# Softmax denominators of an attention stage: key tiles added in pairs on GpSimd before TensorE sums them

## What was changed

POOL adds the probabilities of a batch's two key tiles, one addition of 128x384 for each half of the queries, into a ring of four `pairs` buffers (in space that the weights of the feed-forward layer use later). TensorE's `summed` now takes only these pair sums, with 192 columns in each of the four column groups, and comes at the end of the batch, behind all of `weighted`. ACT copies the sums out in four pieces of 64x192, and DVE's `head_sum` is gone. The order of the work of head n - 1 within head n is another on ACT and on DVE: `reciprocals` comes after `exps(n, 5)`, DVE's `reciprocal` after `row_max(n + 1, 5)`, and `head_result` after `max_to_rows`.

```diff
+            def pair(n, b):
+                first = UNITS * n + BATCH * b
+                for half in range(2):
+                    if first >= 2 * BATCH:
+                        pool.wait_ge(batch_done, first - BATCH)
+                    pool.wait_ge(probs_ready, first + 3 + half)
+                    nc.gpsimd.tensor_tensor(pairs[:, (first // 2 + half) % 4], probs[:, (first + half) % HELD, 0:HALF],
+                                            probs[:, (first + 2 + half) % HELD, 0:HALF], ALU.add)\
+                        .then_inc(pair_ready, 1)
             for n in range(HEADS):
-                refine(n)
-                x_low(n)
+                pair(n, 0)
+                if n:
+                    refine(n - 1)
+                pair(n, 1)
+                if n:
+                    x_low(n - 1)
+                pair(n, 2)
+            refine(HEADS - 1)
+            x_low(HEADS - 1)
...
-                def summed(i, half):
-                    mm(psum[group(2 * i + half), 6, 0:HALF], ones_t[:],
-                       probs[:, (first + 2 * i + half) % HELD, 0:HALF], start=(b == 0), stop=(b == J // 2 - 1))
+                def summed(g):
+                    part, half = divmod(g, 2)
+                    cols = slice(part * QUARTER, (part + 1) * QUARTER)
+                    return mm(psum[group(g), 6, cols], ones_t[:], pairs[:, (first // 2 + half) % 4, cols],
+                              start=(b == 0), stop=(b == J // 2 - 1))
                 pe.wait_ge(probs_ready, first + 2)
                 for g in range(4):
                     weighted(0, g)
-                for half in range(2):
-                    summed(0, half)
                 pe.wait_ge(probs_ready, first + 4)
-                for half in range(2):
-                    summed(1, half)
+                for g in range(4):
+                    weighted(1, g)
                 if between is not None:
                     between()
+                if b == 0 and n:
+                    pe.wait_ge(shift_ready, 4 * n)
+                pe.wait_ge(pair_ready, first // 2 + 2)
                 for g in range(4):
-                    weighted(1, g).then_inc(batch_done, 1)
+                    summed(g).then_inc(batch_done, 1)
...
-            def sums_out(n):
+            def sums_out(n, part):
+                if part == 0:
+                    act.wait_ge(batch_done, UNITS * (n + 1))
+                    if n:
+                        act.wait_ge(off_ready, n)
+                src, cols = ((slice(0, D), slice(0, QUARTER)), (slice(D, P), slice(QUARTER, HALF)))[part]
+                for rows in (slice(0, D), slice(D, P)):
+                    copy(less_sum[rows, cols], psum[src, 6, cols], ACT.Copy, scale=-1.0, bias=-1e-9)\
+                        .then_inc(shift_ready, 1)
...
             def head(n):                       # ACT
                 if n:
-                    sums_out(n - 1)
+                    values_out(n - 1)
                 exps(n, 3)
                 if n:
-                    values_out(n - 1)
+                    sums_out(n - 1, 0)
                 exps(n, 4)
                 if n:
+                    sums_out(n - 1, 1)
+                exps(n, 5)
+                if n:
                     reciprocals(n - 1)
-                exps(n, 5)
...
             def head(n):                       # DVE
                 if after:
                     row_max(n + 1, 2)
-                if n:
-                    head_sum(n - 1)
                 if later:
                     clusters(n + 2)
                 if after:
                     row_max(n + 1, 3)
-                if n:
-                    reciprocal(n - 1)
                 if after:
                     row_max(n + 1, 4)
                     row_max(n + 1, 5)
...
                 if n:
-                    head_result(n - 1)
+                    reciprocal(n - 1)
                 if after:
                     max_to_rows(n + 1, f"max {n + 1}", 0, J)
+                if n:
+                    head_result(n - 1)
```

More of the change, by code:

```diff
@@ L90, in clustered_attention_ffn_moe @@
     HALF = S // 2
+    QUARTER = HALF // 2
     FGR = FF // GROUP
@@ L176, in clustered_attention_ffn_moe @@
         up_lo = alloc(ctx, "up_lo", [P, RING, DC, GROUP], F32R)
+        lend = ExitStack()
+        alloc(lend, "first_groups", [P, (RING - 2) * GP * DM], F32)
+        pairs = alloc(lend, "pairs", [P, 4, HALF], F32)
+        lend.close()
+        assert 4 * HALF <= 2 * GP * DM
         down_hi = alloc(ctx, "down_hi", [P, RING, GP, DM], F32R)
@@ L294, in clustered_attention_ffn_moe @@
         shift_ready = sem("shift_ready")
-        sum_ready = sem("sum_ready")
+        pair_ready = sem("pair_ready")
         log_ready = sem("log_ready")
@@ L903, in batch @@
                         pe.wait_ge(v_out, n)
-                        pe.wait_ge(sum_ready, n)
                 def weighted(i, g):
@@ L1303, in exps @@
                          scale=float(D) ** -0.5).then_inc(probs_ready, 1)
-            def sums_out(n):
-                act.wait_ge(batch_done, UNITS * (n + 1))
-                if n:
-                    act.wait_ge(near_ready, n)
-                for rows, partner in ((slice(0, D), slice(D, P)), (slice(D, P), slice(0, D))):
-                    copy(shifted[rows], psum[partner, 6, 0:HALF], ACT.Copy, scale=-1.0, bias=-1e-9)\
+            def sums_out(n, part):
[6 more added lines that the diff above has]
+                    copy(less_sum[rows, cols], psum[src, 6, cols], ACT.Copy, scale=-1.0, bias=-1e-9)\
                         .then_inc(shift_ready, 1)
             def values_out(n):
+                act.wait_ge(batch_done, UNITS * (n + 1))
                 if n:
@@ L1320, in reciprocals @@
             def reciprocals(n):
-                act.wait_ge(sum_ready, n + 1)
+                act.wait_ge(shift_ready, 4 * (n + 1))
+                if n:
+                    act.wait_ge(near_ready, n)
                 copy(shifted[:], less_sum[:], ACT.Ln, scale=-1.0).then_inc(log_ready, 1)
@@ L1418, in _ @@
                 head(n)
-            sums_out(HEADS - 1)
             values_out(HEADS - 1)
+            for part in range(2):
+                sums_out(HEADS - 1, part)
             reciprocals(HEADS - 1)
@@ L1646, in max_to_rows @@
                 dve.sem_inc(max_rows, 1)
[L1648 to L1652, removed]
             def reciprocal(n):
@@ L1736, in _ @@
                 head(n)
-            head_sum(HEADS - 1)
             def take_y(first, group, halves=None):
```

## What the kernel has to compute

```python
def _attn_ref(q, k, v, centroids):            # q, k, v: 2 x 8 x 768 x 64
    ...
    scores = scale * np.matmul(q, k.transpose(0, 1, 3, 2))
    scores = np.where(mask, scores, -1000000000.0)
    scores = scores - np.max(scores, axis=-1, keepdims=True)
    attn = np.exp(scores)
    attn = attn / (np.sum(attn, axis=-1, keepdims=True) + 1e-09)
    return np.matmul(attn, v).astype(np.float32)
```

## Where the time went without the edit

| what | value |
|---|---|
| median of 3 runs | 892.79 us (889.96 to 893.12) |
| the profiled execution: its time, its span | 893.76 us, 892.0 us |
| PE busy over the span | 870.7 us (98%) |
| DVE, ACT, POOL busy over the span | 494.3, 423.3, 120.8 us |
| from 180 to 220 us, inside the attention stage: PE, DVE, ACT, POOL busy | 40.00, 31.56, 30.83, 5.81 us |
| mean granted TensorE clock | 0.992 |
| chain that ended last: PE, ACT, DVE | 95%, 2%, 2% |
| share of that chain of `weighted` (L909) and `summed` (L913) | 7%, 3% |

### One profiled run, no edit

How to read it: one execution, slowest core, us unless ns; L and a number is a source line. 1 busy time by engine, 2 the same in 40 slices (tenths; PEclk the granted TensorE clock), 3 DMA queues, 4 the chain that set the end, 5 groups by cost and what they waited for, 6 DMA issues and landing times.

```text
span 892.0 us, 13732 instructions
## 1 busy us (share of the span) xinstructions
PE 870.7 (98%) x5091; PEld 673.0 (75%) x5091; DVE 494.3 (55%) x901; ACT 423.3 (47%) x741; POOL 120.8 (14%) x133
## 2 busy tenths in 40 slices
PE   5899999999999999999999999999999999999995
PEld 2565656556557888878887888888888888888885
DVE  6677878787644543646355546644534353534363
ACT  5577777777674222452244423343424242433350
POOL 4011111111111000003200230500000000005062
PEclk9999999999999999999999998999999999999998
DMA  5143544455464332324342361745254443527473
GB/s 129 37 116 108 165 120 116 117 160 155 150 199 145 118 102 91 115 95 154 130 141 94 107 217 48 222 144 182 97 184 142 165 150 120 176 94 272 159 238 147
DMA packets 80215, 125.42 MB, mean 141 GB/s; under 512 B 9018, under 2 KB 43834, under 8 KB 80160
## 3 DMA queue, kind: packets, MB, share of 16 engines
q1 hardware_dynamic: 75232, 110.38, 39.2%
q0 software_dynamic: 4928, 14.35, 4.5%
HBM read 89.12 MB, written 29.39 MB: 133 GB/s over the span
## 4 chain that ended last, share of the span: by engine, by line
PE 95%; ACT 2%; DVE 2%; issue 1%; POOL 0%; DMA 0%; POOLq 0%; ACTq 0%; DVEq 0%; SPq 0%
PE psum L1006 11%; PE psum L1007 11%; PE psum L1008 11%; PE psum L1021 10%; PE psum L1022 10%; PE psum L1023 10%; PE psum L909 7%; PE psum L870 5%; PE psum L891 4%; PE psum L892 4%; PE psum L913 3%; PE psum L1019 2%; PE psum L1018 2%; PE psum L830 2%; PE psum L1205 1%; PE psum L932 1%
## 5 line engine op out<-in xcount | busy, mean ns | idle before, releaser
L1021 PE MATMUL psum<-down_hi,hid_hi 128*128 128x512 f32 x384 | 151.2, 394 | 0.4 <-DVE hid_lo L1939 0.4
L1022 PE MATMUL psum<-down_lo,hid_hi 128*128 128x512 f32 x384 | 150.0, 391 | 0.0
L1023 PE MATMUL psum<-down_hi,hid_lo 128*128 128x512 f32 x384 | 149.9, 390 | 0.0
L1633 DVE TENSOR_REDUCE neg_max<-psum 128x1 f32<-128x768 f32 x96 | 91.3, 956 | 50.2 <-PE psum L870 50.1
L1512 ACT ACTIVATE hid_hi<-psum 128x448 fp32r<-128x448 f32 x64 | 34.8, 543 | 173.5 <-PE psum L1008 173.5
L1674 DVE TENSOR_TENSOR up_lo<-raw,up_hi 128x1024 fp32r<-128x1024 f32 x56 | 68.5, 1224 | 61.7 <-ACT down_hi L1348 61.7
L1999 DVE SCALAR_TENSOR_TENSOR hid_lo<-psum,hid_hi 128x384 fp32r<-128x384 f32 x64 | 35.6, 557 | 111.5 <-ACT hid_hi L1512 111.4
L1302 ACT ACTIVATE probs<-psum 128x384 f32<-128x384 f32 x192 | 86.5, 487 | 17.2 <-PE psum L892 16.2
L1007 PE MATMUL psum<-sx_lo,up_hi 128*128 128x448 f32 x256 | 93.6, 366 | 0.0
L1006 PE MATMUL psum<-sx_hi,up_hi 128*128 128x448 f32 x256 | 93.6, 366 | 0.0
L1008 PE MATMUL psum<-sx_hi,up_lo 128*128 128x448 f32 x256 | 93.5, 365 | 0.0
(11 more groups left out here) (238 smaller groups left out, 1453.5 us busy)
## 6 DMA issues: line engine op xcount, KB each, us to landing
raw<-in_moe_w SPq DMA_DIRECT2D x64, 512.0 KB, 4.3
raw<-in_moe_w_in SPq DMA_DIRECT2D x24, 512.0 KB, 3.6
raw<-in_moe_w_out SPq DMA_DIRECT2D x24, 512.0 KB, 5.1
slot_x<-zeros SPq DMA_DIRECT2D x7, 1024.0 KB, 6.1
slot_rows<-slot_x SPq DMA_DIRECT2D x8, 768.0 KB, 6.7
raw_q<-in_q SPq DMA_DIRECT2D x30, 192.0 KB, 3.3
raw_k<-in_k SPq DMA_DIRECT2D x30, 192.0 KB, 3.7
slot_y<-y_sb SPq DMA_DIRECT2D x7, 768.0 KB, 3.6
```

Source lines behind the costliest of these rows:

```text
L1021: mm(dst, hid_hi[:, held, cols], down_hi[:, slot, f % GP], start=(f == 0), stop=False)
L1022: mm(dst, hid_hi[:, held, cols], down_lo[:, slot, f % GP], start=False, stop=False)
L1023: return mm(dst, hid_lo[:, held, cols], down_hi[:, slot, f % GP], start=False, stop=(f == pieces - 1))
L1633: dv.tensor_reduce(neg_max[:, m % 2, i:i + 1], psum[:, held:held + 2, 0:HALF], AX.XY, ALU.max, negate=True)\
```

## Measured

The kernel now needs 0.98% more time.

The changed kernel takes 900.93 us (median of 4 runs, 899.38 to 901.97); the kernel before took 892.87 us beside it. The ratio is 1.0098, 95% interval 1.0082 to 1.0114: slower by about 8 us.

What follows compares the result with a forecast made beforehand. TensorE was taken to bound the attention stage. From 892.8 us, 15.4 gained by half-width sums and 13.3 given back in waits made 890.7, stated as 890.5 us, 8 times in 10 between 880 and 896.

Steps and rivals of the forecast that it cites:

- sums with half the columns: TensorE's sums of a batch: 0.64 us of its queue become about 0.32; over 48 batches 15.4 us gained.
- TensorE's waits under the new order of DVE's work: Attention heads: exponential of unit 10 ends late, turned unit 13 waits about 0.95 us in each of 14 heads, 13.3 us lost.
- nothing for POOL's additions: POOL, nearly free: six additions a head, 1.12 us each; pair sums ready with half a microsecond to spare, no cost entered.
- TensorE bounds the stage: Attention stage: TensorE busy all 40 us from 180 to 220 us, other engines at most 32; what leaves its queue is gained.
- 14 waits of the forecast: TensorE's turned unit 13 standing about 0.95 us for its bank, once in each of 14 heads: 13.3 us given back.
- The slow side: Attention stage: each wait passes 1.3 us (18.2) and pair sums come 0.1 us late in each batch (4.8): 900.4 us.

## Review

### Why the prediction was wrong

The forecast was 890.5 us, in a range of 880 to 896; the kernel took 900.93, against 892.87 before. The sum was a gain of 15.4 us from sums with half the columns, less 13.3 us for TensorE's waits under the new order of DVE's work, and nothing for POOL's additions.

**The main cause of the slowdown is the new order on DVE: `head_result` behind `max_to_rows`.** The changed kernel with this put back (and DVE's `reciprocal` moved ahead of the last row maximum, out of its way) took 884.56 us, 16.4 less; the kernel before with only this order changed took 901.31 us against 891.88. In the changed kernel DVE stood idle for 0.21 us between `reciprocal` and `max_to_rows`, so it is `head_result` that counts. The path: `max_to_rows` takes 0.95 us on DVE, the result `head_x` comes behind it, ACT takes its high part `head_hi` in order ahead of the exponentials of units 10 and 11, and TensorE's turned scores of unit 13 wait for the bank that the exponential of unit 10 frees. In the changed kernel they wait for `probs` 15 times, 14.7 us in all; with the order put back, once, 1.2 us.

Point by point:

- That TensorE bounds the stage, and that the sums with half the columns give back half of 0.64 us in each batch: right. Two groups of sums take 0.33 us in the trace.
- That the new order makes TensorE stand about 0.95 us in each head: right in mechanism and nearly in size. Between kernels that differ in this order alone, a head takes 15.37 and 14.35 us: 1.02 us. Over the 12 heads from 1 to 13 that is 12.2 us, where 0.95 a head had been put. From the start of `max_to_rows` in head 13 to the feed-forward layer the same two kernels take 36.4 and 32.2 us, another 4.2. Two of the 14 waits of the forecast lie in that stretch, 1.9 us; the other 2.3 us were not in it. The rows show them: the wait in head 14 was 1.48 us long, a pair sum behind it came 1.19 us late, and the last exponentials were waited for 1.41 us in place of 0.71. So the term of 13.3 us measured 16.4.
- That POOL's additions cost nothing, because POOL is nearly free: this is the step that failed. The term for the order was 3.1 us short, and the rest of the 10.4 us by which the forecast was off, about 7, had no term at all. The prediction looked only at whether the pair sums would be ready, and in the middle heads they were: from 60 to 225 us TensorE never waits for one. With the same additions on other data, read by nobody, the kernel before took 904.86 us against 891.88; with additions of one column, 893.42 against 893.19. Long additions on POOL and DVE's operations on two SBUF tensors hold each other up, and TensorE then waits for row maxima.
- How much of that the changed kernel itself pays is bounded, not isolated: no run had its new order without its additions, and none separates them from ACT's new order and its four shorter copies of the sums. With the result put back first, the change gained 7.3 us where the sums alone should give 15.4, so 8.1 us are missing. The starts of `max_to_rows` in head 1 and head 13 say where. Between them a head takes 14.35 us, where 15.07 less three batches of 0.32 would be 14.11: 0.24 in each of 12 heads, 2.9 us; 3.6 us in the last stretch (32.2 us against 30.9 less seven batches of 0.32, 28.6); the rest of about 1.5 us ahead of head 1's, where the granted clock was 0.82 up to 30 us and 0.91 from 30 to 45 us in the traced execution, and 0.94 and 1.00 before. That execution took 885.77 us, 1.2 more than the median, so part of this is its clock and not the kernel. In its last stretch TensorE waits 2.2 us for pair sums (1.2 and 1.0) and 1.9 us for exponentials. In the middle heads DVE's `reciprocal` takes 857 ns in place of 558 and `kb` 1726 in place of 1010, both beside POOL's additions; from 60 to 225 us TensorE's scores wait for row maxima 7 times, 1.1 us in all, where they never did before. These waits do not add up to the whole 2.9 us of the middle heads, and the rest stays open.
- The slow side was named with 900.4 us, but its terms were not those measured: the wait was 1.02 us a head and not 1.3 in the middle heads, and the pair sums were late 3 times, not in each batch. That it came so near to 900.93 is luck.

The sum then goes: 892.9 - 15.4 for the half-width sums, + 16.4 for the order, + about 7 for what came with the additions = 901. The 7 is what is left over, not a measurement; it is the 8.1 of above, less the 1.0 us by which the kernel before was faster when it ran beside the kernel with the result put back (891.88 against 892.87). The prediction had - 15.4 + 13.3 and nothing for the last term.

The changed kernel's last stretch, from its timeline, shows both kinds of loss (L915 are the turned scores, L932 is `weighted`, L938 `summed`):

```profile
253.94 0.44 PE L915 MATMUL psum<-qa,ka 102*128 102x384 f32 x1 [1.48 <-ACT probs L1328]
...
254.56 5.62 POOL L715 TENSOR_TENSOR pairs<-probs 128x384 f32<-128x384 f32 x4
...
256.57 2.01 DVE L1704 TENSOR_TENSOR down_lo<-raw,down_hi 128x1024 fp32r<-128x1024 f32 x1
257.56 0.53 PE L938 MATMUL psum<-pairs,ones_t 128*32 128x192 f32 x8 [1.19 <-POOL pairs L715]
...
270.59 0.85 PE L932 MATMUL psum<-probs,vx 128*32 128x386 f32 x8 [1.41 <-ACT probs L1328]
...
272.68 0.53 PE L938 MATMUL psum<-pairs,ones_t 128*32 128x192 f32 x8 [1.23 <-POOL pairs L715]
```

Four additions take 5.62 us, 1.40 each in place of 1.02, while DVE's `down_lo` takes 2.01 us in place of 1.22; the sums of that batch wait 1.19 us for the last pair. TensorE's very last batch waits 1.41 us for its exponentials and then 1.23 us for the additions, with no other matmul between them. The kernel with the result put back has two late pair sums there as well (0.96 and 1.23 us).

### What to carry to other kernels

When work is taken off the bounding engine, follow every in-order queue that frees its buffers: one 0.95 us operation moved in front of another on DVE, which was busy for 55% of the span, held ACT's queue and through it TensorE, and turned a gain of 7 us into a loss of 8. Two changes in one edit can have opposite signs, so put the order back alone before giving up the idea. An engine's idle share (POOL was busy for 14%) does not say that more work on it is free: check which operations of its neighbour will run beside it, and what waits closely behind those.

### What the runs showed of the hardware

- Additions on POOL (two SBUF inputs) and DVE operations with two SBUF inputs hardly run side by side. In the kernel before with additions nobody reads, `kb` went from 1010 to 1762 ns and `onehot` from 357 to 1063, while the row maxima, which read PSUM, stayed at 953 ns (956 before). In the same run `less_sum`, with one input in PSUM and one in SBUF, took its usual 0.54 us from 158.82 us on, beside an addition that began at 158.89 and took its usual 1.01. The Trainium skill's page "SBUF — State Buffer", section "SBUF: two separate sides", calls the port pair of DVE and GpSimd an exclusive lock, which a DVE operation with two SBUF inputs and a GpSimd operation that reads SBUF contend for, and that the one that starts first holds for its whole instruction. The timelines agree to within 0.2 us: `onehot` started 0.15 us after a POOL operation of 1.01 us and ended at 161.90, 0.21 us after that one's end, where it takes 0.36 by itself. They agree in the other direction too: the addition that came during `qb` took 1.60 us in place of 1.01, and ended 0.86 us after `qb`.
- Behind a wait TensorE's weight load no longer lies beside earlier matmuls, but here this cost at most 0.1 us. In the changed kernel the first matmul starts with its load, at 208.70 and 208.69, and takes 0.44 us in place of 0.34; in a running stream the load starts 0.17 us ahead of it. A head grew by 1.02 us with a wait of 0.92, and in the kernel before with the result late by 0.62 with a wait of 0.60. The 1.23 us for which the loads stood are therefore not the cost of the wait.
- After the last waits of the stage the granted clock was lower for a while. The changed kernel's stretches (PE, PEld, DVE, ACT and POOL busy, granted clock, DMA share, GB/s):

```profile
270.00:275.00 5.00, 3.18 (x21) 1.79 (x22) 0.00 (x0) 2.11 (x7) 2.62 (x3) 0.83 0.82 263
275.00:280.00 5.00, 5.00 (x20) 4.04 (x19) 1.54 (x3) 4.64 (x7) 1.01 (x1) 0.83 0.13 30
```

In shorter stretches of the same trace the clock is 1.00 up to 273 us, 0.63 from 273 to 274, 0.50 from 274 to 276, which is the level of 1.2 GHz, 0.67 from 276 to 277, and 1.00 again from there. From 268 to 273 us TensorE had been busy for 2.36 of 5 us; while the clock was at 0.50 it was busy all the time. The matmuls of the feed-forward layer then started 0.43 us apart, where they start 0.23 apart from 277 us on (their rows read 0.63 and 0.39). Seven such steps make about 1.4 us, an estimate from these rows. In the kernel before the clock stayed at 1.00 from 245 to 285 us.
